# Score matmuls that read Q in place with a stride, in a linear-attention and two-MLP kernel

### What does this kernel compute?

```python
# attention: B, H, S, D = 4, 8, 768, 48; complex decay a, real q, k, v, y
scale = np.minimum(mag, 0.999) / (mag + 1e-06)          # mag = |a|
for t in range(S):
    S_re, S_im = ar * S_re - ai * S_im + k_t v_t^T, ar * S_im + ai * S_re
    y[t] = q_t @ S_re
# mixture: 4 experts of 384 -> 1024 -> 384, every token through every expert
out += p[:, e:e + 1] * (np.maximum(x @ w1[e], 0) @ w2[e])
# second MLP: 384 -> 2048 -> 384
g = np.maximum(0.01 * h, h); return g @ w_out           # h = x @ w_in
```

### What does the change do?

The tile `qx`, its copies and its semaphore go. The score matmul takes its moving operand straight from Q: at level s, m = 2^(s-1), the second of every two blocks of m elements, so 32 columns with gaps; the last level reads 64 columns in a row. The Q product of level l now waits for the score burst that reads the same blocks. The slots of bursts, products and copies change; the Q product of level 0 stands in slot 1 of its own chunk instead of slot 14 of the chunk before.

```diff
-PE_AT = {0: ["s1"], 3: ["s2"], 4: ["s3"], 6: ["s4"], 7: ["s5"], 9: ["s6"], 10: ["s7"],
+PE_AT = {0: ["s1"], 2: ["s2"], 3: ["s3"], 5: ["s4"], 6: ["s5"], 8: ["s6"], 9: ["s7"],
          11: ["t"], 12: ["z"], 14: ["x"]}
-ACT_AT = {0: ["k1"], 1: ["n1"], 2: ["x3"], 3: ["n2"], 4: ["k2", "x4"], 5: ["k3", "x5", "n3"], 6: ["x6"], 7: ["k4", "n4"],
-          8: ["x7", "k5"], 10: ["k6", "o"], 11: ["t"], 12: ["c"], 13: ["+x1"], 14: ["y", "s", "+k0"], 15: ["+x2"]}
-DVE_AT = {0: ["q1"], 1: ["k1", "m1"], 2: ["+n1"], 3: ["q2", "m2"],
-          4: ["k2", "q3", "+n2"], 5: ["m3", "k3", "q4"], 6: ["m4", "+n3"],
-          7: ["k4", "q5", "m5"], 8: ["k5", "q6", "+n4", "+u0", "+u1"], 9: ["m6", "+u2", "+u3", "+u4", "+u5"],
-          10: ["k6", "+d6", "+d5", "+d4", "+d3", "+d2"], 11: ["+d1", "+d0"],
-          12: ["+w"], 13: ["+m0", "s"], 14: ["+q0", "+k0", "y"]}
+ACT_AT = {0: ["n1"], 1: ["k1"], 2: ["n2"], 3: ["k2"], 4: ["k3", "n3"], 6: ["k4", "n4"], 7: ["k5"],
+          9: ["k6"], 10: ["o"], 11: ["t"], 12: ["c"], 14: ["y", "s", "+k0"]}
+DVE_AT = {1: ["q0", "k1", "m1", "+n1"], 2: ["q1", "k2", "m2"], 3: ["q2", "k3", "m3", "+n2"],
+          5: ["q3", "k4", "m4", "+n3"], 6: ["q4", "k5", "m5"], 7: ["+n4", "+u0"], 8: ["q5", "m6", "+u1"],
+          9: ["q6", "k6", "+u2", "+u3", "+u4", "+u5"], 10: ["+d6", "+d5", "+d4", "+d3", "+d2"],
+          11: ["+d1", "+d0"], 12: ["+w"], 13: ["+m0", "s"], 14: ["+k0", "y"]}
...
-        qx = sb("qx", [P, 2, 2, NP, C // 2])
...
-            for what in ("x1", "k0", "x2"):
-                attend(0, 0, what)
+            attend(0, 0, "k0")
...
-            dve.memset(qx[:], 0.0).then_inc(zeroed_v, 1)
...
                 dve.wait_ge(q_rdy, n * 8 + l + 1)
-                dve.wait_ge(qx_rdy, n * 7 + l + 1)
+                dve.wait_ge(sc_done, n * 8 + l + 2)
                 dve.tensor_tensor(q, q, block_decay(c, l, 0), ALU.mult).then_inc(q_rdy, 1)
...
-                         "d6", "d5", "d4", "d3", "d2", "d1", "d0", "w", "m0", "k0", "q0"):
+                         "d6", "d5", "d4", "d3", "d2", "d1", "d0", "w", "m0", "k0"):
...
-                pe.wait_ge(qx_rdy, n * 7 + s)
+                pe.wait_ge(q_rdy, n * 8 + s)
...
+                m = 1 << (s - 1)
...
-                                    to = sc[o, hf, a * C:a * C + C // 4]
+                                    to = sc[o, hf, a * C:a * C + C // 4].rearrange("p (j m) -> p j m", m=m)
                                     w = K[r, s % 2, pl, a * C + 64 * sh:a * C + 64 * sh + 64]
-                                    x = qx[r, s % 2, pl, a, C // 4 * sh:C // 4 * sh + C // 4]
+                                    x = Q[r, c % 2, pl, a * C + 64 * sh:a * C + 64 * sh + 64]\
+                                        .rearrange("p (j two m) -> p j two m", two=2, m=m)[:, :, 1]
...
-                                    x = qx[r, s % 2, pl, a + sh]
+                                    x = Q[r, c % 2, pl, (a + sh) * C + 64:(a + sh) * C + 128]
```

More of the change, by code:

```diff
@@ L174, in program @@
         t_step = sem("t_step")
-        qx_rdy = sem("qx_rdy")
         sc_done = sem("sc_done")
@@ L468, in norm @@
                     act.activation(n_g[:], n_g[:], ACT.Copy, scale=-EPS, bias=1.0).then_inc(n_act, 1)
[L470 to L477, removed]
             def copy_k(n, c, l):
@@ L495, in attend @@
                 n = n_of(b, c)
-                if what[0] == "x":
-                    expand(n, (b, c), int(what[1]))
-                elif what[0] == "k":
+                if what[0] == "k":
                     copy_k(n, (b, c), int(what[1]))
@@ L608, in _ @@
             dve.memset(A[:], 0.0).then_inc(zeroed_v, 1)
-            dve.memset(qx[:], 0.0).then_inc(zeroed_v, 1)
-            dve.wait_ge(zeroed_v, 8)
+            dve.wait_ge(zeroed_v, 7)
             for hf in range(2):
                 dve.memset(heads[64 * hf:64 * hf + 64, hf:hf + 1], 1.0).then_inc(zeroed_v, 1)
-            dve.wait_ge(zeroed_v, 10)
+            dve.wait_ge(zeroed_v, 9)
             dve.memset(p_rec[:], 0.0).then_inc(zeroed, 1)
```

### Where does the old version spend its time?

One profiled execution on the slowest core, in us unless ns is written; L12 is line 12 of the kernel. 1 busy time (PEld: TensorE's weight loads), 2 busy tenths in 40 slices (PEclk: granted clock), 3 DMA queues, 4 the chain that ended last, 5 costly groups with the idle time before them and its releaser, 6 DMA issues.

```text
span 1726.5 us, 48694 instructions
## 1 busy us (share of the span) xinstructions
PE 1631.1 (94%) x20040; PEld 1531.1 (89%) x20040; DVE 1127.4 (65%) x2376; ACT 770.5 (45%) x1549; POOL 177.0 (10%) x238
## 2 busy tenths in 40 slices
PE   2888899999999999999999999999999999999999
PEld 1555788899999999999998999999999999999998
DVE  7677588786776686685785785775785775732221
ACT  3565545444444444444444445345445445332222
POOL 2110233220010010010010010110110110000000
PEclk9899899999999999999999999999999999999999
DMA  4697799888677767578667667578667777578866
GB/s 140 205 320 245 261 340 385 270 322 258 198 225 229 217 216 244 177 232 258 209 210 231 205 221 238 164 245 263 212 195 242 208 222 225 157 229 253 254 218 207
DMA packets 176218, 403.52 MB, mean 234 GB/s; under 512 B 31616, under 2 KB 65408, under 8 KB 176000
## 3 DMA queue, kind: packets, MB, share of 16 engines
q1 hardware_dynamic: 176000, 400.42, 72.2%
HBM read 357.88 MB, written 42.47 MB: 232 GB/s over the span
## 4 chain that ended last, share of the span: by engine, by line
PE 83%; DVE 3%; issue 2%; DMA 2%; SPq 0%; ACT 0%; DVEq 0%; ACTq 0%
PE ops L1015 34%; PE hps L1001 34%; PE sc L897 8%; PE yps L924 3%; DMA wb<-split 1%; DVE n_mw L644 1%; PE sc L973 1%; PE sc L910 1%; PE yps L950 1%; PE ops L1044 1%; PE yps L959 0%; DVE U L648 0%; DVE U L647 0%; DVE hid L861 0%; DMA wa<-split 0%
## 5 line engine op out<-in xcount | busy, mean ns | idle before, releaser
L1015 PE MATMUL ops<-wb,hid 128*128 128x384 f32 x3456 | 670.3, 340 | 8.7 <-DMA wb<-split 3.2
L1015 PEld LDWEIGHTS ops<-wb,hid 128*128 128x128 f32 x3456 | 594.8, 188 | 17.9 <-issue 6.9
L1001 PE MATMUL hps<-xt,wa 128*128 128x384 f32 x2304 | 444.3, 336 | 4.3 <-DMA wa<-split 3.3
L1001 PEld LDWEIGHTS hps<-xt,wa 128*128 128x128 f32 x2304 | 401.8, 188 | 6.3 <-DMA wa<-split 3.4
L861 DVE TENSOR_TENSOR hid<-act_t,hid 128x384 fp32r<-128x384 f32 x384 | 223.4, 582 | 255.8 <-ACT act_t L567 178.6
L567 ACT ACTIVATE hid<-hps 128x384 fp32r<-128x384 f32 x256 | 125.7, 491 | 473.3 <-PE hps L1001 473.3
L897 PEld LDWEIGHTS sc<-qx,K 64*64 64x64 f32 x9984 | 166.6, 138 | 78.0 <-issue 77.2
L1001 PE MATMUL hps<-x2t,wa 128*128 128x384 f32 x1152 | 218.2, 336 | 11.7 <-issue 11.7
L897 PE MATMUL sc<-qx,K 64*64 64x32 f32 (+1 forms) x9984 | 185.3, 223 | 31.3 <-ACT qx L476 20.4
L1001 PEld LDWEIGHTS hps<-x2t,wa 128*128 128x128 f32 x1152 | 200.3, 188 | 13.9 <-issue 13.6
L701 DVE TENSOR_TENSOR Q<-Q,T 128x512 f32<-128x512 f32 x168 | 115.7, 689 | 140.8 <-ACT qx L476 136.8
(11 more groups left out here) (109 smaller groups left out, 1319.8 us busy)
## 6 DMA issues: line engine op xcount, KB each, us to landing
wa<-split SPq DMA_DIRECT2D x384, 384.0 KB, 4.0
wb<-split SPq DMA_DIRECT2D x384, 384.0 KB, 3.8
split<-w_split SPq DMA_DIRECT2D x36, 768.0 KB, 6.5
ins<-heads_in SPq DMA_DIRECT2D x48, 512.0 KB, 7.0
split<-hid SPq DMA_DIRECT2D x12, 768.0 KB, 5.2
w_raw<-w SPq DMA_DIRECT2D x40, 192.0 KB, 6.0
act_t<-w SPq DMA_DIRECT2D x24, 192.0 KB, 5.4
vd<-values SPq DMA_DIRECT2D x24, 192.0 KB, 3.9
```

Source lines behind the costliest of these rows:

```text
L1001: mm = pe.matmul(hps[:, j % 2, 0:TB], w[:, a, k], x[:, c, k], start=(k + a + c == 0), stop=(k == KT_ - 1 and a == 1))
L1015: mm = pe.matmul(ops[:, t, 0:DM], hid[:, j % RH, a, t * C:(t + 1) * C], wb[:, j % RB, c], start=first and a + c == 0, stop=last and a == 1)
```

### How long did it take before?

| what | value |
|---|---|
| median of 3 runs (lowest, highest) | 1731.07 us (1728.22, 1731.47) |
| profiled execution: its own time, its span | 1728.2 us, 1726.5 us |
| TensorE busy | 1631.1 us (94%) |
| VectorE busy | 1127.4 us (65%) |
| ScalarE busy | 770.5 us (45%) |
| mean granted TensorE clock | 0.989 |
| TensorE busy, 220 to 1500 us of the span | 1255.3 of 1280 us |
| TensorE busy, 60 to 80 and 120 to 140 us | 12.05 and 13.23 of 20 us |

### Did it help?

The edit hardly moved the run time (+0.36%).

The changed kernel takes 1736.22 us (median of 20 runs) against 1730.17 us before (20 runs): ratio 1.0036, 95% interval 1.0022 to 1.005, so 0.36% slower. The profiled executions are 1737.63 us (span 1735.9) and 1728.2 us (span 1726.5). TensorE's busy time rose from 1631.1 to 1636.9 us, ScalarE's fell from 770.5 to 674.5 us. Medians are those of the fast runs: left out are one slow run of the kernel with copies in the new slots (3211 us, one of six) and one of the kernel before (1767 us, one of 17).

The account below looks back on a forecast made before the run. The prediction took TensorE to set the time wherever feed-forward and attention run together. It summed 1731.1 − 0.7 (start) + 6.3 (third-chunk waits) = 1736.7, rounded to 1736 us, within 1726 to 1745.

Parts of the forecast that it names:

- The strided operand is read at the old rate.: Score matmuls where feed-forward and attention run together: reading Q with a stride costs no extra time on their 185.3 us.
- Two waits, 0.4 and 0.5 us, in the third chunk of seven phases, 6.3 us.: Third chunk, after the transposes: score bursts wait for VectorE's products and merge, losing 7 × 0.9 = 6.3 us.
- About 0.7 us at the start, the first copy.: Before the very first score product: the copy, last 0.64 us of a 20.4 us wait, goes; about 0.7 us gained.
- The first phase, without feed-forward, is even.: First phase: bursts one slot earlier balance back-to-back bursts that wait longer, so no net change.
- What was to make it even, bursts a slot earlier: First phase: score bursts one slot earlier, set against back-to-back bursts that wait longer; no separate size given.
- The strongest way to another end: bursts a slot earlier give back some 3 us a chunk in the first phase.: First phase's three chunks: VectorE freed a slot sooner where TensorE idles, some 3 us each, 1728 us; chance of faster 0.24.

### Why was the prediction right, and where it was not?

The forecast was 1736 us, slower; measured 1736.2 us, slower by 0.36%. The main cause was named rightly: without the copies a Q product may run only after the burst that reads Q, and the next burst waits for it, so VectorE's Q product, K product and merge stand between two bursts. With the K product alone taken out of that order, all else as changed, the time fell from 1736.2 to 1725.8 us, below the kernel before. With the copies kept and the work only moved to the new slots it was 1712.3 us. But that the total agrees to 0.2 us is luck: between the profiled executions two parts in which the forecast saw no change moved by 9.3 and 6.2 us, against each other.

- "The strided operand is read at the old rate." Right: 185.3 us of score matmuls before and after, 1.14 us for a burst. The Trainium skill ("SBUF — State Buffer", section "Door 1: The DMA port swizzle") says that on-chip memory is read in lines of 16 bytes and that two hits a line are enough for full rate; with 4-byte elements the tightest stride here, every second element, has two, and the trace agrees: 223 and 224 ns for one matmul.
- "Two waits, 0.4 and 0.5 us, in the third chunk of seven phases, 6.3 us." Right in place and size: 0.38 to 0.39 and 0.40 to 0.42 us in six phases; in the first of the seven 0.38 and 1.27 us. The sum is 6.4 us.
- "About 0.7 us at the start, the first copy." Wrong: the first burst came at 32.17 us instead of 32.25. VectorE's first merge ended there too, so another wait took the copy's place. (The forecast's sum of 1736.7 was also rounded the wrong way, to 1736.)
- "The first phase, without feed-forward, is even." Wrong, and this is the step that failed. It grew from 152.2 to 161.5 us: TensorE stood idle 3.7 us more, and the same matmuls took 5.6 us more. The idle time is that of the bursts that follow one another with nothing between them: the gap between the second and third burst of each chunk grew from 1.0 to 2.2 us, and one of 1.95 us in the first chunk to 2.18. The matmuls took longer because TensorE's granted clock fell behind these gaps, in the second chunk from 1.00 to 0.65 and then 0.50, where it had stayed at 1.00; the forecast did not price the clock.
- What was to make it even, bursts a slot earlier, did not come either. With the copies kept, the new slots cut TensorE's three waits for the next chunk's first merge from 17.2 to 9.7 us; in the changed kernel they stayed at 17.3. The last Q product, in VectorE's strict order, held the whole preparation of the next chunk until the last burst was over. Taking that product out of the way moved the first feed-forward matmul from 190.4 to 184.1 us (both with the merge ahead of the K product); putting it there, with its wait, in the kernel with copies moved it from 176.7 to 185.6.
- The error was hidden by another. The stretch after the first phase, to slot 32, became 6.2 us shorter (143.0 to 136.8), which had not been forecast. It comes from the new slots: a kernel that reads in place in the old slots took 144.8 us there, one with the slots but with copies kept 137.2, and ScalarE loaded as before changed nothing (135.6). The two errors left 3.1 us.
- "The strongest way to another end: bursts a slot earlier give back some 3 us a chunk in the first phase." The mechanism is real: with copies the new slots shortened this phase by 7.9 us, 2.5 us a chunk of it in the waits for the next merge. In the change the last Q product ate it.

What stays open: with the merge ahead and the last Q product late, reading in place is still 1723.2 us against 1712.3 with copies (on two chips, ratios to the kernel before 0.9958 and 0.9901). In the first phase the two profiled executions differ by 7.4 us, most of it 3.3 in the waits for the next merge, 1.3 in the gaps between bursts (1.6 against 1.0 us ahead of the third) and 2.6 in matmuls that took longer. None of these was tried alone.

### What carries over to other kernels?

A compact copy that looks like overhead on an engine with time to spare can be what lets a producer overwrite the original early; before it is taken away, list what must then wait for the reader. When a chain between two bursts has become serial, put only what the next burst needs into it, and the rest behind: here moving the K product of about 0.7 us behind the merge, between five pairs of bursts a chunk, was worth 10 us. On an engine that works in strict order, as VectorE did here, a wait delays all that stands behind it, so put work that needs no partner ahead of work that does: one product that waited 1.8 us a chunk for its burst moved the next phase by 8.9 us. And test slots and data path apart: the new slots with the copies kept were worth 1%, and reading in place cost more than that.

### What did the runs show of the hardware?

TensorE's granted clock fell between its two levels, 2.4 and 1.2 GHz, after short gaps between bursts. In the kernel before, after a gap of 1.03 us, the matmuls behind the third burst ran at full pace:

```profile
89.77 1.13 PE L897 MATMUL sc<-qx,K 64*64 64x32 f32 x64 [1.03 <-issue]
90.83 0.91 PE L1027 MATMUL ops<-act_t,ident 128*128 128x384 f32 x2
```

In the changed kernel, after 2.20 us, the same two matmuls took 1.65 us:

```profile
93.60 1.16 PE L884 MATMUL sc<-Q,K 64*64 64x32 f32 x64 [2.20 <-issue]
94.69 1.65 PE L1014 MATMUL ops<-act_t,ident 128*128 128x384 f32 x2
```

The granted clock of the changed kernel there is 0.65 and then 0.50, the lower level, and 1.00 in all of 86 to 96 us before the change:

```profile
94.00:96.00 2.00, 2.00 (x53) 0.65 1.00 363
96.00:98.00 2.00, 2.00 (x4) 0.50 1.04 406
```

So a gap that is 1.2 us longer cost more than that: in the first phase 3.7 us of idle time came with 5.6 us of longer matmuls. In this place of the second and third chunk the same happened after the 1.60 us gaps of the kernel with the merge ahead (1.63 and 1.48 us behind them), and not after the 1.04 us gaps with copies in the new slots (0.91 us). A gap of 1.27 us that ended at 342.67 us of the changed kernel, with feed-forward work before it and a burst behind it, was not followed by a fall.

There are also holes in the middle of a burst where no wait is in the program. In the changed kernel one came 60 matmuls into the third burst of a third chunk, right after the new 0.40 us wait, and the clock fell behind it (timeline, then stretches as above):

```profile
537.07 1.12 PE L884 MATMUL sc<-Q,K 64*64 64x32 f32 x60 [0.40 <-issue]
540.08 0.31 PE L884 MATMUL sc<-Q,K 64*64 64x32 f32 x4 [1.89 <-issue]
```

```profile
539.00:541.00 2.00, 0.92 (x8) 1.00 0.92 359
543.00:545.00 2.00, 2.00 (x8) 0.50 0.70 195
```

The kernel before has such holes too (2.18 us up to 1072.35), and so has the one with copies in the new slots (1.78 us up to 521.15). The traces point to the instructions themselves, which come by a DMA queue of their own (the page's line of the changed kernel: packets, MB, share):

```profile
q8 instruction: 161, 2.64, 0.6%
```

In the eight traces of this case 31 holes of more than 0.3 us lie inside a group of matmuls that has no wait, and every one ends 1.2 to 1.6 us after the end of one of these 16 KB transfers; the hole that ends at 540.08 us follows one that ran from 537.71 to 538.67. In 30 of the 31 that transfer had begun 13.7 to 22.5 us after the one before, where about 10 us is usual. So TensorE probably stood without instructions; no run tested it. The profiled execution of the changed kernel has four such holes (5.2 us), that of the kernel before two (2.8 us): part of the spread of 10 to 14 us between executions.
